# Expert loop of a fused attention and expert kernel: x transposed one product sooner, up products in two bank pairs, two buffers of turned blocks, splits reordered

## What was changed

`x_T` of a tile stands ahead of the up product of the tile before, where it stood behind it. Up products use two pairs of banks by turns (`up_bank`), and `turned` has two buffers, so the waits between them reach one tile further back. On VectorE the split of x and the split of w1 stand ahead of both halves of the turning; before, the split of w1 stood between the halves and the split of x behind them. On ScalarE `move_out` stands ahead of `new_w2`.

```diff
--- before.py
+++ after.py
@@ -223,7 +223,7 @@
     raw2 = place("raw2", (P, KE * DM))
     w2_hi = place("w2_hi", (P, 2 * KE * DM), F32R)
     h_sb = place("h_sb", (P, FE), where=at[0])
-    turned = place("turned", (P, MOVED, DM))
+    turned = place("turned", (P, 2, MOVED, DM))
     assert at[0] <= w_lo_at
     at[0] = w_lo_at
     w1 = place("w1", (P, 2 * W1_SPAN), F32R)
@@ -281,6 +281,9 @@
 
     def b_bank(f):
         return bank[2 * f % 3]
+
+    def up_bank(s, o):
+        return bank[2 * (1 - s) + o]
 
     def a_bank(f):
         return bank[(2 * f + 1) % 3]
@@ -1340,7 +1343,7 @@
         def move_out(i, s):
 
             act.wait_ge(h_turned, 2 * (i - 2))
-            act.dma_start(blocks[s].rearrange("(o t) j c -> (t j) o c", o=MOVED), turned).then_inc(turned_out, 16)
+            act.dma_start(blocks[s].rearrange("(o t) j c -> (t j) o c", o=MOVED), turned[:, s]).then_inc(turned_out, 16)
 
         def move_in(i, s):
 
@@ -1363,8 +1366,8 @@
             high_moved(i)
             move_in(i + 1, 1 - s)
             next_w1(i + 2)
+            move_out(i + 2, s)
             new_w2(i + 1)
-            move_out(i + 2, s)
 
         def pair(n):
             tile(2 * n + 3, 1)
@@ -1417,9 +1420,12 @@
         def out_blocks(a):
             return a.rearrange("p (q i k) -> p q k i", q=Q, i=QP)
 
-        def turn_h(i, o):
-            dve.wait_ge(h_done, 2 * i + o + 1)
-            nc.vector.transpose(out_blocks(turned[:, o]), in_blocks(bank[o])).then_inc(h_turned, 1)
+        def turn(i, s):
+            if not isinstance(i, int):
+                dve.wait_ge(turned_out, (i - 4) * 16)
+            for o in range(2):
+                dve.wait_ge(h_done, 2 * i + o + 1)
+                nc.vector.transpose(out_blocks(turned[:, s, o]), in_blocks(up_bank(s, o))).then_inc(h_turned, 1)
 
         def next_w1(i):
             with dve.If(entry(dve, i, NEW_NEXT) == 1):
@@ -1429,18 +1435,12 @@
             with dve.If(entry(dve, i, NEW_HERE) == 1):
                 split_w2(dve, False, entry(dve, i, RUN))
 
-        def turn(i, s):
-            if not isinstance(i, int) or i > 3:
-                dve.wait_ge(turned_out, (i - 3) * 16)
-            turn_h(i, 0)
-            next_w1(i)
-            turn_h(i, 1)
-            split_xe(dve, i + 1, 1 - s)
-
         def tile(i, s):
 
             scale_y(i - 1, 1 - s).then_inc(ye_read, 1)
             low_moved(i)
+            split_xe(dve, i + 3, 1 - s)
+            next_w1(i + 2)
             turn(i + 2, s)
             new_w2(i + 1)
 
@@ -1457,7 +1457,11 @@
         new_w2(2)
         hT_rest(dve, 2)
         scale_y(1, 1).then_inc(ye_read, 1)
+        split_xe(dve, 4, 0)
+        next_w1(3)
         turn(3, 1)
+        split_xe(dve, 5, 1)
+        next_w1(4)
         turn(4, 0)
         new_w2(3)
         pairs = dve.value_load(n_pairs[0:1, 0:1], min_val=PAIRS_MIN, max_val=PAIRS_MAX)
@@ -1532,13 +1536,14 @@
                 pe.wait_ge(early, 2)
             pe.wait_ge(w1_lo_done, run * PARTS + PARTS)
             for o in range(2):
-                if not isinstance(i, int) or i > 3:
-                    pe.wait_ge(h_turned, 2 * (i - 4) + o + 1)
+                if not isinstance(i, int):
+                    pe.wait_ge(h_turned, 2 * (i - 5) + o + 1)
+                to = bank[o] if isinstance(i, int) and i < FIRST + 1 else up_bank(s, o)
                 for k in range(KD):
                     if between is not None and (o, k) in between:
                         between[o, k]()
                     for m, (x, w) in enumerate(((xe_hi, w1_hi), (xe_hi, w1_lo), (xe_lo, w1_hi))):
-                        ins = nc.tensor.matmul(bank[o], x[:, s, k, :], w[:, bass.ds(half + (k * FE + o * 512), 512)],
+                        ins = nc.tensor.matmul(to, x[:, s, k, :], w[:, bass.ds(half + (k * FE + o * 512), 512)],
                                                start=(k == 0 and m == 0), stop=(k == KD - 1 and m == 2))
                 ins.then_inc(h_done, 1)
 
@@ -1578,11 +1583,11 @@
 
         def pair(n):
             before_odd, before_even, odd, even = (run_of(r) for r in runs_down + runs_up)
+            x_T(pe, 2 * n + 6, 0, n + 3, bank[4])
             up(2 * n + 5, 1, odd)
-            x_T(pe, 2 * n + 6, 0, n + 3, bank[4])
             down(2 * n + 3, 1, before_odd)
+            x_T(pe, 2 * n + 7, 1, n + 3, bank[4])
             up(2 * n + 6, 0, even)
-            x_T(pe, 2 * n + 7, 1, n + 3, bank[4])
             down(2 * n + 4, 0, before_even)
             pe.reg_mov(runs_down[0], odd)
             pe.reg_mov(runs_down[1], even)
@@ -1608,8 +1613,8 @@
         up(3, 1, third)
         x_T(pe, 4, 0, 2, bank[4])
         down(2, 0, second)
+        x_T(pe, 5, 1, 2, bank[4])
         up(4, 0, fourth)
-        x_T(pe, 5, 1, 2, bank[4])
         load_run(runs_up[0], 5)
         load_run(runs_up[1], 6)
         in_later_pairs(pe, pairs, pair)
```

## The computation

```python
def _moe2_ref(x, w_gate, w_output_gate, w1, w2):      # x 3072x512, w1 8x512x1024, w2 8x1024x512
    logits = x @ w_gate
    e_idx = np.argmax(logits, axis=1)
    ...
    for e in range(E):
        mask = e_idx == e
        h = np.maximum(x[mask] @ w1[e], 0.0)
        ye = h @ w2[e]
        out[mask] = gate_w[mask, None] * eom[mask, e, None] * ye
```

## Where the time went without the edit

| | before |
|---|---|
| median of 3 runs | 1075.73 us (1075.39 to 1078.1) |
| profiled execution: its time, its span | 1072.82 us, 1071.0 us |
| TensorE busy | 1010.1 us (94%) |
| VectorE busy | 662.8 us (62%) |
| ScalarE busy | 282.7 us (26%) |
| granted TensorE clock, mean | 0.974 |
| TensorE busy from 720 to 1071 us | 295 us of 351 |

### Profiler output for the unedited kernel

How to read it: one execution, slowest core, us unless ns; L and a number is a source line. 1 busy time by engine, 2 the same in 40 slices (tenths; PEclk the granted TensorE clock), 3 DMA queues, 4 the chain that set the end, 5 groups by cost and what they waited for, 6 DMA issues and landing times.

```text
span 1071.0 us, 17384 instructions
## 1 busy us (share of the span) xinstructions
PE 1010.1 (94%) x5550; PEld 827.3 (77%) x5551; DVE 662.8 (62%) x1387; ACT 282.7 (26%) x443; POOL 117.9 (11%) x109
## 2 busy tenths in 40 slices
PE   9999999999999999999999999997797979788795
PEld 6888888888888888888888888876586857577584
DVE  4554442777477667747776885854666656576672
ACT  2543332211221122122112122222332333242331
POOL 5780000000000000000000000021111112011111
PEclk9999999999999999999999999998898989898899
DMA  9999402210511141132104230156756646556532
GB/s 363 380 332 295 110 1 54 76 50 20 138 49 41 50 119 40 40 91 77 50 21 147 96 112 21 40 204 219 233 168 210 209 172 212 176 171 216 172 106 83
DMA packets 88762, 143.56 MB, mean 134 GB/s; under 512 B 10933, under 2 KB 50293, under 8 KB 88192
## 3 DMA queue, kind: packets, MB, share of 16 engines
q1 hardware_dynamic: 51200, 103.40, 30.6%
q10 hardware_dynamic: 32944, 25.27, 8.1%
q0 software_dynamic: 4560, 14.18, 4.0%
HBM read 113.41 MB, written 30.19 MB: 134 GB/s over the span
## 4 chain that ended last, share of the span: by engine, by line
PE 70%; DVE 7%; DMA 6%; ACTq 6%; issue 5%; ACT 3%; DVEq 1%; SPq 1%; POOL 0%; POOLq 0%
PE bank L1084 37%; PE bank L1112 18%; PE bank L1541 5%; PE bank L1565 5%; ACTq L1350 3%; DMA blocks<-turned 3%; ACTq L1260 2%; DMA rows<-in_steps 2%; DVE hT_lo L1409 2%; ACT w_hi L720 1%; DVE w L723 1%; PE bank L599 1%; PE bank L569 1%; ACT hT_hi L1338 1%; DMA raw<-in_w 1%
## 5 line engine op out<-in xcount | busy, mean ns | idle before, releaser
L1016 DVE SCALAR_TENSOR_TENSOR products<-y_sb,gate_row 128x512 f32<-128x512 f32 x320 | 221.1, 691 | 13.0 <-ACT y_sb L834 2.9
L1084 PE MATMUL bank<-x_hi,wab_hi 128*128 128x512 f32 x576 | 224.2, 389 | 0.2 <-issue 0.2
L1084 PE MATMUL bank<-x_hi,wab_lo 128*128 128x512 f32 x576 | 224.1, 389 | 0.0
L1084 PE MATMUL bank<-x_lo,wab_hi 128*128 128x512 f32 x576 | 224.1, 389 | 0.0
L1541 PE MATMUL bank<-w,xe 128*128 (+1 forms) x648 | 172.1, 424 | 46.3 <-DVE xe L697 45.3
L1541 PEld LDWEIGHTS bank<-w,xe 128*128 128x128 f32 x648 | 131.2, 205 | 81.9 <-issue 50.7
L1030 DVE TENSOR_TENSOR g_sb<-bank,b_sb 128x512 f32<-128x512 f32 x72 | 49.8, 691 | 138.6 <-PE bank L1084 138.6
L1084 PEld LDWEIGHTS bank<-x_hi,wab_hi 128*128 128x128 f32 x576 | 108.2, 188 | 22.8 <-issue 0.4
L1084 PEld LDWEIGHTS bank<-x_hi,wab_lo 128*128 128x128 f32 x576 | 108.1, 188 | 22.5
L1084 PEld LDWEIGHTS bank<-x_lo,wab_hi 128*128 128x128 f32 x576 | 108.1, 188 | 22.4
L1112 PE MATMUL bank<-wo_hi,g_hi 128*128 128x512 f32 x288 | 112.8, 392 | 0.0
(11 more groups left out here) (182 smaller groups left out, 1075.8 us busy)
## 6 DMA issues: line engine op xcount, KB each, us to landing
raw<-in_w SPq DMA_DIRECT2D x64, 512.0 KB, 6.5
gate_row<-xT_dram SPq DMA_DIRECT2D x80, 256.0 KB, 3.2
rows<-in_steps SPq DMA_DIRECT2D x20, 768.0 KB, 7.5
blocks<-turned ACTq DMA_DIRECT2D x24, 512.0 KB, 2.8
swapped<-blocks ACTq DMA_DIRECT2D x96, 128.0 KB, 3.5
rows<-in_steps SPq DMA_DIRECT2D x24, 256.0 KB, 8.5
wab_raw<-in_weights SPq DMA_DIRECT2D x24, 256.0 KB, 9.5
x_rows<-y_sb SPq DMA_DIRECT2D x6, 1024.0 KB, 8.3
```

The source lines that it names most:

```text
L1016: nc.vector.scalar_tensor_tensor(products, y_sb[:, t], 1.0, gate_row[e % GATE_SLOTS], ALU.mult, ALU.mult, accum_out=L3[:, t, e:e + 1]).the ...
L1084: ins = nc.tensor.matmul(to, wab(w, f, j), x[s][:, k, :], start=(k == 0 and m == 0), stop=(k == KD - 1 and m == 2))
```

## Timing with the edit

Run time went up by 1.0%.

| | before | changed |
|---|---|---|
| median | 1075.65 us | 1087.18 us (1085.75 to 1089.29, 4 runs) |
| ratio, 95% interval | | 1.0104 (1.0081 to 1.0127) |
| profiled execution: its time, its span | 1072.82 us, 1071.0 us | 1089.29 us, 1087.5 us |
| TensorE's waits behind 700 us by what stood still, us (those under 1 us left out) | up 45.3, down 3.7 and 2.2 | up 5.4, x transpose 17.4, down 31.1 and 2.2 |

The changed kernel is slower by 1.0%. The forecast was 1058 us.

The account below looks back on a forecast made before the run. TensorE was taken to set the pace in the expert loop, except for its waits where a new expert begins. 2.63 us less, 8 times, 21 us, with 3 us taken off: 1075.7 less 18, 1058 us, from 1045 to 1069.

Parts of the forecast that it names:

- The wait for the x split: TensorE ahead of a new expert's up product: 45.3 us in 8 waits, each to end 2.63 us sooner, 21 us in all.
- the w1 split itself: What remains in front of the up product once the x split goes first; some 3 us of each wait stay.
- ScalarE's reordering: On ScalarE: the change leaves the start of its w1 split where it is; `move_out` ahead of `new_w2` got no term.
- The return through DRAM: Turned blocks' way stays as long while tiles come closer; part of the gain returns as down product waits, 3 us.
- The way to a slower kernel that was named: Transpose of x waits for gathered rows delayed by weight loads, 3 us in 8 experts, about 1082 us; slower: chance 0.09.
- The second banks and the second buffer: Second pair of banks and second buffer of turned blocks take waits from VectorE that mostly lie off the path.
- The slow clock: TensorE's product after a wait takes 7.59 us against 5.75; a shorter wait still costs that, nothing counted for it.

## Review

### Why the prediction was wrong

The main cause of the slower kernel is one moved line of ScalarE's program. Its store of the turned blocks of h (`move_out`), which waits until VectorE has turned them, now stands ahead of its split of the new w2 (`new_w2`). With that line alone put back the changed kernel took 1069.0 us: 18.2 us less than the 1087.2 as changed, and 6.7 us less than the kernel before (1075.7).

In TensorE's waits: the change took away the 45.3 us for the x split and put 31.1 us for the low part of h (`hT_lo`, ahead of the down product) and 17.4 us for gathered rows in their place. The 31.1 us need a second condition. VectorE turns h behind the w1 split, so the store leaves right behind the weight loads, takes 10.33 us and makes the next turning late; `move_out` then hands that delay on to the w2 split, to VectorE's scaling and to the low part of h. This condition is no part of the change: in the kernel before, the second half of the turning stood behind the w1 split too, and a store took 9.38 us. With the turning put ahead of the w1 split, and ScalarE's order as changed, the kernel took 1069.3 us and the waits for the low part of h fell to 8.1 us.

Point by point:

- **The wait for the x split was where the time lay, and the split leaves it: right.** It was 45.3 us in 8 waits before and none in the loop after. What the forecast left standing, the w1 split itself at some 3 us an expert, was nearly right in size: with ScalarE's order put back and the gathers sooner, TensorE waited 26.5 us for it in 7 waits, 3.8 us each. That is 18.8 us less than the 45.3, where 21 us less had been forecast; 2.63 us were taken off 8 waits, but the first of the eight was only 1.64 us long.
- **ScalarE's reordering was given no price: this step failed.** The forecast said that the change leaves the start of ScalarE's w1 split where it is, and gave the swap of `move_out` and `new_w2` no term at all. VectorE's waits for ScalarE's high part of w2 were 8.7 us before, 26.8 us in the changed kernel and 10.7 us with that one line put back, which took 18.2 us off. Put into the kernel before by itself, the line cost 9.1 us.
- **The return through DRAM was mis-sized.** The forecast saw that a store of turned blocks took 9.38 us beside a weight load, and took 3 us off the gain for the down product's waits. They grew from 3.7 to 31.1 us. The stores were already nearly as slow before (9.4 us at most against 10.6), but TensorE came late to the down product that needs the blocks. In the kernel before, the reads of the blocks, the low part of h and the down product, behind the store that was issued at 865.68:

```profile
875.15 1.82 ACTq L1350 DMA_DIRECT2D swapped<-blocks  x4
...
882.08 2.11 DVE L1409 SCALAR_TENSOR_TENSOR hT_lo<-swapped,hT_hi 128x512 fp32r<-128x512 f32 x2 [0.27 <-ACT hT_hi L1338]
886.67 0.48 PE L1565 MATMUL bank<-w_hi,hT_hi 128*128 x1
```

  The low part was whole at 884.19 us, 2.48 us ahead of the down product. TensorE had stood 6.77 us at the up product before. An estimate from these rows: without that wait it would have been there at 879.90, while the low part, 5.21 us behind the issue of the reads as in the changed kernel (784.22 to 789.43), could begin only at 880.36. So taking the wait away lets the slow store through to TensorE. Even with ScalarE's order put back and the gathers sooner 11.5 us of waits for the low part stayed, and the kernel took 1064.4 us, 6 us over the forecast. With seven eighths of the later weights not loaded the changed kernel took 1049.9 us, 37 us less, the kernel before 13 us less.
- **The way to a slower kernel that was named did occur, but is the smaller part.** It was that the transpose of x, now ahead of the up product, waits for its gathered rows, for a time of 1082 us. The measured 1087 us lie near that by luck: the transpose did wait 17.4 us in 7 waits. With the gathers one step sooner these waits were gone, yet the time fell by 4.7 us only, with ScalarE's order changed (1087.2 to 1082.5) or put back (1069.0 to 1064.4), since the wait for the w1 split stood behind them: it rose from 5.4 to 27.5 us and from 5.3 to 26.5 us.
- **The second banks and the second buffer were said to be mostly off the path: nearly right.** With the old, stricter waits the version with ScalarE's order put back and the gathers sooner took 4.0 us more (1068.4 against 1064.4).
- **The slow clock: it was expected to stay behind each wait, and not to spread.** The shorter waits, of 2.2 to 3.9 us, nearly all cost it too, and there are more of them. In the timelines behind 724 us, 8 products of 24 matmuls before took over 6.2 us, 16.2 us in sum above 5.8 each; in the changed kernel 14 did, 23.2 us in sum. With 4.9 us more waiting (56.1 against 51.2) this is 12 of the 16.5 us by which the spans differ; the rest is not accounted for one by one.

The clock in the changed kernel. Start and end, length, busy time of each engine, then the granted share of full speed (the last but two of the numbers) in the down product that follows a wait of 3.10 us, and in a later one that follows without a wait.

```profile
805.86:813.25 7.39, 7.38 (x24) 5.59 (x24) 3.16 (x6) 2.59 (x3) 1.54 (x2) 0.77 0.98 320
...
824.20:829.80 5.60, 5.60 (x26) 4.49 (x25) 2.49 (x4) 0.00 (x0) 0.00 (x0) 1.00 0.61 242
```

0.77 is a mean of the two levels, 1.2 and 2.4 GHz, over the 7.39 us. After the longest wait, 8.59 us, single matmuls can be read at the lower level:

```profile
746.11 0.79 PE L1570 MATMUL bank<-w_hi,hT_hi 128*128 x1 [8.59 <-DVE hT_lo L1412]
746.70 0.63 PE L1570 MATMUL bank<-w_lo,hT_hi 128*128 x1
747.12 0.63 PE L1570 MATMUL bank<-w_hi,hT_lo 128*128 x1
```

From the second on they start 0.42 to 0.43 us apart here, and 0.23 us apart where no wait precedes (the down product from 779.36 us). The Trainium skill, page "TensorE: Matmul & The Clock Gate", Part 1, under "Wait — 56ns, not 53.3ns?", gives 426.7 ns from start to start for 512 columns on the cold array and 215.7 ns on the warm one; this trace agrees with the first and shows somewhat more for the second.

On the store behind the loads: 512 KB took 2.8 us at the least and 10.6 us at the most in the changed kernel, and 4.9 us at the most with seven eighths of the later weights not loaded. The store is issued by ScalarE and the loads by SyncE. The Trainium skill, page "DMA: Bandwidth & Descriptors", section "Issuing engines are not separate DMA queues", says that transfers interleave on the same 16 DMA engines whichever engine issued them; these numbers agree with it.

### What to carry to other kernels

In this kernel a transfer that waited for another engine held what stood behind it in the issuing engine's program: the w2 copies began at 797.95 us, behind the store that had waited until 795.42. So an "earlier" issue in program order can delay the work that it overtakes; look at what it waits for before moving it ahead. Before pricing the end of a long wait, follow the loop's other round trips (here turning, store, read, high and low part) through the same stretch: a wait that goes away uncovers what it hid. Where two late things act in series, test each alone: here the mend of either one brought 18 us. In this kernel the best single edit was not in the change: ScalarE's w1 split ahead of its reads of the blocks took 30 us off the kernel before (1046.9 against 1077.3 beside it).

### What the runs showed of the hardware that was not expected

A wait of 3.10 us cost TensorE 1.6 us more in the product behind it (7.39 us against 5.73 to 5.84), nearly as much as the 6.77 us wait in the kernel before (7.59 against 5.75). Waits of 0.91 and 1.54 us cost nothing (5.83 and 5.86 us). One of 2.24 us cost as much as the long ones (7.33 us) in the changed kernel, and one of 2.23 us nothing (5.72) in the kernel before. So several waits of some 3 us were dearer here than one long wait of the same sum.

ScalarE's dependent work began late behind the store that had waited: the store was issued at 795.42 us and the first w2 copy behind it ran at 797.95, and the chain shows reads of the tile table for the branches in between, from 795.84 to 797.64.
